# The first expert tile taken by thirds, and a new order of VectorE's first chunks

### What is the reference?

```python
# attention, for every step t
cur = einsum('bhd,bhe->bhde', u[None] * k[t], v[t])
y[t] = einsum('bhd,bhde->bhe', r[t], state + cur)
state = w[None, :, :, None] * state + einsum('bhd,bhe->bhde', k[t], v[t])

# experts: x is (3072, 384), w1[e] (384, 1024), w2[e] (1024, 384)
do_compute = x @ w_skip > 0
e_idx = argmax(xc @ w_gate, axis=1)          # xc: the rows with do_compute
y[e_idx == e] = gate_w * (relu(xc[e_idx == e] @ w1[e]) @ w2[e])
out[do_compute] = xc + y

# dense: w_in (384, 2048), w_out (2048, 384)
h = x @ w_in
g = h * tanh(log1p(exp(h)))
return g @ w_out
```

### What was edited?

Four things. In the first expert tile the three thirds are turned into three different banks, each third signals by itself through the turn, the cast and the subtraction, and the first product runs with the thirds as its outer loop, so that the four banks of hidden values are all filled across the three thirds. TensorE's first two tiles therefore stand ahead of its loop. In the first chunk VectorE forms r's product before it waits for k's table. `decayed` of chunk 2 moves ahead of the mask of chunk 1. The zero blocks are issued one chunk later, and TensorE waits for the wide gate table only before it is used first.

```diff
--- before.py
+++ after.py
@@ -341,10 +341,10 @@
         scattered = sem("scattered")
         pool_go = sem("pool_go")
         rows_written = count_sem("rows_written")
-        xe_turned = count_sem("xe_turned")
+        xe_turned = sem("xe_turned")
         x_kept = count_sem("x_kept")
-        xe_high = count_sem("xe_high")
-        xe_split = count_sem("xe_split")
+        xe_high = sem("xe_high")
+        xe_split = sem("xe_split")
         w1_high = count_sem("w1_high")
         w1_split = count_sem("w1_split")
         w2_high = [count_sem(f"w2_high{n}") for n in range(2)]
@@ -529,9 +529,9 @@
             for b in range(B):
                 for c in range(NC):
                     chunk(b, c)
-                    if b == 0 and 1 <= c <= 4:
+                    if b == 0 and 2 <= c <= 5:
                         sp.wait_ge(zero_rows, 1)
-                        for e in range((c - 1) * E // 4, c * E // 4):
+                        for e in range((c - 2) * E // 4, (c - 1) * E // 4):
                             sp.dma_start(sorted_rows[(e + 1) * REG:(e + 1) * REG + LT, :].rearrange("(h p) n -> p h n", p=P),
                                          y_tok[:]).then_inc(tails_cleared, 16)
                     if (b, c) == (1, 3):
@@ -687,8 +687,8 @@
             dve.wait_ge(back_ready, 1)
             nc.vector.tensor_tensor(r_pow[:, :, 0:MID], r_pow[:, :, MID:C],
                                     w_back[:].unsqueeze(2).to_broadcast([P, PAIRS, MID]), ALU.mult).then_inc(r_grown, 1)
+            dve.wait_ge(squared, POW)
             dve.wait_ge(r_grown, POW - 1)
-            dve.wait_ge(squared, POW)
 
             def decayed(b, c):
                 n = c % RING
@@ -696,6 +696,8 @@
                 dve.wait_ge(turned_loaded[n], load_done(b, c))
                 dve.wait_ge(y_done, done(i - 3))
                 nc.vector.tensor_tensor(rT[:, c % 3, :], turned_in[:, n, 0], r_pow[:].rearrange("p q t -> p (q t)"), ALU.mult)
+                if isinstance(i, int) and i == 0:
+                    dve.wait_ge(k_grown, POW - 1)
                 dve.wait_ge(att_done[1], done(i - 2))
                 nc.vector.tensor_tensor(kT[:, c % 2, :], turned_in[:, n, 1], k_pow[:].rearrange("p q t -> p (q t)"),
                                         ALU.mult).then_inc(dec_ready, 1)
@@ -778,7 +780,6 @@
                 stepped(13)
                 nc.vector.reciprocal(x_all[:, bass.ds(i0, size), GATE], total[:, 0:size]).then_inc(step, 1)
 
-            dve.wait_ge(k_grown, POW - 1)
             decayed(0, 0)
             decayed(0, 1)
             dve.wait_ge(pool_consts, 5)
@@ -806,6 +807,8 @@
                         result(b, c - 1)
                     elif not first:
                         result(b - 1, NC - 1)
+                    if c == 0 and first:
+                        decayed(b, 2)
                     if c + 1 < NC:
                         masked(b, c + 1)
                         summed(b, c)
@@ -814,7 +817,8 @@
                     if c == 2 and not first:
                         number(main_route, b - 1, NC, (b - 1) * NC)
                     if c + 2 < NC:
-                        decayed(b, c + 2)
+                        if c > 0 or not first:
+                            decayed(b, c + 2)
                     elif not last:
                         decayed(b + 1, c + 2 - NC)
                     if c + 1 < NC:
@@ -1155,7 +1159,6 @@
             mm.then_inc(pow_turned, 1)
             scores(0, 0)
             pe.wait_ge(pow_ready, 1)
-            pe.wait_ge(wide_ready, 1)
             def batch(b, first, last):
                 for c in range(NC):
                     if c + 1 < NC:
@@ -1174,6 +1177,8 @@
                     elif not first:
                         turn_x(b - 1, NC - 1)
                     from_chunk(b, c)
+                    if c == 0 and first:
+                        pe.wait_ge(wide_ready, 1)
                     if c == 2 and not first:
                         pe.wait_ge(ranks_ready, b + LEAD)
                     if c > 0:
@@ -1258,6 +1263,7 @@
         ps_xb = psum("ps_xb", [P, 512])
         ps_out2 = [psum(f"ps_out2{n}", [P, 512]) for n in range(2)]
         x_parts = [ps_x[:, 0:TT], ps_x[:, TT:2 * TT], ps_xb[:, 0:TT]]
+        first_parts = [ps_x[:, 0:TT], ps_xb[:, 0:TT], ps_out2[0][:, 0:TT]]
         ps_h2 = ps_h
         ps_res = [ps_x, ps_xb, ps_out2[0], ps_out2[1]]
 
@@ -1414,6 +1420,11 @@
                     nc.scalar.activation(xe_hi[:, 0:2, :], ps_x[:, 0:2 * TT].rearrange("p (j n) -> p j n", j=2), ACT.Copy)
                     nc.scalar.activation(xe_hi[:, 2, :], x_parts[2], ACT.Copy).then_inc(xe_high, 1)
 
+                def first_x_high():
+                    for j in range(KT):
+                        act.wait_ge(xe_turned, j + 1)
+                        nc.scalar.activation(xe_hi[:, j, :], first_parts[j], ACT.Copy).then_inc(xe_high, 1)
+
                 def w2_to_high(t, n):
                     half = slice(n * FT // 2, (n + 1) * FT // 2)
                     act.wait_ge(w2_loaded, t * 16 + 16)
@@ -1446,7 +1457,7 @@
 
                 for n in range(2):
                     w2_to_high(0, n)
-                x_high(0)
+                first_x_high()
                 two_tiles(0, False)
                 with act.Fori(1, E // 2 - 1) as m:
                     two_tiles(m, True)
@@ -1561,6 +1572,12 @@
                     nc.vector.tensor_tensor(xe_lo[:, 2, :], x_parts[2], xe_hi[:, 2, :].bitcast(F32),
                                             ALU.subtract).then_inc(xe_split, 1)
 
+                def first_x_low():
+                    for j in range(KT):
+                        dve.wait_ge(xe_high, j + 1)
+                        nc.vector.tensor_tensor(xe_lo[:, j, :], first_parts[j], xe_hi[:, j, :].bitcast(F32),
+                                                ALU.subtract).then_inc(xe_split, 1)
+
                 def w2_to_low(t, n):
                     half = slice(n * FT // 2, (n + 1) * FT // 2)
                     dve.wait_ge(w2_high[n], now(t))
@@ -1600,7 +1617,7 @@
 
                 for n in range(2):
                     w2_to_low(0, n)
-                x_low(0)
+                first_x_low()
                 list_rest(dve)
                 two_tiles(0, False)
                 with dve.Fori(1, E // 2 - 1) as m:
@@ -1784,6 +1801,37 @@
                                                      x_tok[0:rows, par, h, j * P:(j + 1) * P], ident[0:rows, 0:rows])
                     mm.then_inc(xe_turned, 1)
 
+                def turn_first_tile():
+                    pe.wait_ge(x_loaded[0], arrived(0, 0))
+                    for j in range(KT):
+                        for h in range(2):
+                            rows = HALVES[h]
+                            mm = nc.tensor.transpose(first_parts[j][:, h * P:h * P + rows],
+                                                     x_tok[0:rows, 0, h, j * P:(j + 1) * P], ident[0:rows, 0:rows])
+                        mm.then_inc(xe_turned, 1)
+
+                def up_first_tile():
+                    pe.wait_ge(w1_split, now(0))
+                    for j in range(KT):
+                        pe.wait_ge(xe_high, j + 1)
+                        for f in range(FT):
+                            n = f // HB
+                            dst = ps_h[n][:, (f % HB) * TT:(f % HB + 1) * TT]
+                            cols = slice(f * P, (f + 1) * P)
+                            nc.tensor.matmul(dst, w1_hi[:, j, cols], xe_hi[:, j, :], start=(j == 0 and f % HB == 0), stop=False,
+                                             skip_group_check=True)
+                            nc.tensor.matmul(dst, w1_lo[0][:, j, cols], xe_hi[:, j, :], start=False, stop=False,
+                                             skip_group_check=True)
+                        pe.wait_ge(xe_split, j + 1)
+                        for f in range(FT):
+                            n = f // HB
+                            dst = ps_h[n][:, (f % HB) * TT:(f % HB + 1) * TT]
+                            cols = slice(f * P, (f + 1) * P)
+                            mm = nc.tensor.matmul(dst, w1_hi[:, j, cols], xe_lo[:, j, :], start=False,
+                                                  stop=(j == KT - 1 and f % HB == HB - 1), skip_group_check=True)
+                            if j == KT - 1 and f % HB == HB - 1:
+                                mm.then_inc(h_done[n], 1)
+
                 def up(t, par):
                     pe.wait_ge(xe_split, now(t))
                     pe.wait_ge(w1_split, now(t))
@@ -1814,14 +1862,21 @@
                         mm = nc.tensor.matmul(dst, h_lo[:, f, toks], w2_hi[:, f, :], start=False, stop=(f == FT - 1))
                     mm.then_inc(y_half[h], 1)
 
-                turn_tile(0, 0)
-                with pe.Fori(0, E // 2 - 1) as m:
+                def one_tile(t, par):
+                    turn_tile(t + 1, 1 - par)
+                    for h in range(2):
+                        down(t, h)
+
```

(10 more changed lines are left out.)

### Where does the old version spend its time?

How to read it: one execution, slowest core, us unless ns; L and a number is a source line. 1 busy time by engine, 2 the same in 40 slices (tenths; PEclk the granted TensorE clock), 3 DMA queues, 4 the chain that set the end, 5 groups by cost and what they waited for, 6 DMA issues and landing times.

```text
span 737.6 us, 11960 instructions
## 1 busy us (share of the span) xinstructions
PE 691.9 (94%) x4424; PEld 644.1 (87%) x4424; DVE 514.6 (70%) x604; ACT 476.5 (65%) x775; POOL 185.4 (25%) x173
## 2 busy tenths in 40 slices
PE   4999999946999999899989999999999999999994
PEld 4999889945999999888879999999999999999994
DVE  6778797847666666727786777767666777777682
ACT  2779787951666666336885776666676767766652
POOL 6446587740133323600000300020030003000202
PEclk9999999986999999999999999999999999999998
DMA  8968978426488787210010100011000101000101
GB/s 285 297 238 291 352 230 296 155 102 216 166 258 284 276 282 239 70 53 1 0 44 1 43 11 33 0 43 43 0 32 11 43 0 43 0 1 1 43 1 43
DMA packets 36815, 83.42 MB, mean 113 GB/s; under 512 B 4074, under 2 KB 19580, under 8 KB 36770
## 3 DMA queue, kind: packets, MB, share of 16 engines
q1 hardware_dynamic: 31728, 70.85, 28.8%
q0 software_dynamic: 4096, 11.77, 4.2%
q10 hardware_dynamic: 946, 0.21, 0.2%
HBM read 67.89 MB, written 15.79 MB: 113 GB/s over the span
## 4 chain that ended last, share of the span: by engine, by line
PE 81%; DVE 6%; ACT 3%; issue 3%; DMA 2%; POOL 2%; POOLq 0%; ACTq 0%; DVEq 0%; SPq 0%
PE ps_h L1858 8%; PE ps_h L1860 8%; PE ps_h L1859 8%; PE ps_y L1120 4%; PE ps_out L1876 4%; PE ps_out L1874 4%; PE ps_out L1875 4%; PE ps_out L1812 3%; PE ps_out L1814 3%; PE ps_out L1813 3%; PE ps_att L1084 3%; PE ps_h L1797 3%; PE ps_h L1799 3%; PE ps_h L1798 3%; PE ps_kv L1096 2%
## 5 line engine op out<-in xcount | busy, mean ns | idle before, releaser
L1396 POOL DMA_INDIRECT out_rows<-res,ids x24 | 35.0, 1458 | 377.4 <-ACT res L1482 332.8
L1858 PE MATMUL ps_h<-x_hi,both_hi 128*128 128x512 f32 x288 | 112.6, 391 | 0.0
L1860 PE MATMUL ps_h<-x_hi,both_lo 128*128 128x512 f32 x288 | 112.4, 390 | 0.0
L1859 PE MATMUL ps_h<-x_lo,both_hi 128*128 128x512 f32 x288 | 112.0, 389 | 0.0
L1505 ACT ACTIVATE h<-ps_h 128x512 f32<-128x512 f32 x92 | 53.7, 599 | 71.2 <-PE ps_h L1860 70.1
L1727 DVE SCALAR_TENSOR_TENSOR n<-e 128x2048 f32<-128x2048 f32 x24 | 55.0, 2291 | 40.2 <-ACT e L1509 40.2
L1723 DVE TENSOR_SCALAR e<-h 128x2048 f32<-128x2048 f32 x23 | 28.2, 1227 | 66.0 <-ACT h L1505 66.0
L1509 ACT ACTIVATE e<-e 128x2048 f32<-128x2048 f32 x24 | 46.0, 1915 | 29.3 <-DVE e L1723 29.3
L1860 PEld LDWEIGHTS ps_h<-x_hi,both_lo 128*128 128x128 f32 x288 | 54.0, 188 | 11.8
L1859 PEld LDWEIGHTS ps_h<-x_lo,both_hi 128*128 128x128 f32 x288 | 54.1, 188 | 10.6
L1858 PEld LDWEIGHTS ps_h<-x_hi,both_hi 128*128 128x128 f32 x288 | 54.1, 188 | 10.4
(11 more groups left out here) (247 smaller groups left out, 1878.4 us busy)
## 6 DMA issues: line engine op xcount, KB each, us to landing
turned_in<-in_turned_rk SPq DMA_DIRECT2D x24, 512.0 KB, 4.5
w_raw<-in_moe_w SPq DMA_DIRECT2D x8, 1536.0 KB, 8.9
w_in<-in_moe_w SPq DMA_DIRECT2D x8, 1536.0 KB, 7.0
rk_in<-in_rows_rk SPq DMA_DIRECT2D x24, 384.0 KB, 4.7
v_in<-in_rows_v SPq DMA_DIRECT2D x24, 256.0 KB, 5.9
both_raw<-in_w_pieces SPq DMA_DIRECT2D x8, 768.0 KB, 4.9
x<-sorted_rows SPq DMA_DIRECT2D x6, 772.0 KB, 4.6
sorted_rows<-y_tok SPq DMA_DIRECT2D x8, 386.0 KB, 8.2
```

What stands on the lines that cost most here:

```text
L1858: nc.tensor.matmul(ps_h2[f][:], win_hi[:, j, cols], x2_hi[:, j, :], start=(j == 0), stop=False)
L1859: nc.tensor.matmul(ps_h2[f][:], win_hi[:, j, cols], x2_lo[:, j, :], start=False, stop=False)
L1860: mm = nc.tensor.matmul(ps_h2[f][:], win_lo[:, j, cols], x2_hi[:, j, :], start=False, stop=(j == KT - 1))
```

### What were the times without the change?

| what | value |
|---|---|
| median of 3 runs | 735.55 us (735.24 to 739.99) |
| the profiled execution, time of its own | 739.38 us |
| span of its profile | 737.6 us |
| TensorE busy | 691.9 us, 94% |
| VectorE, ScalarE, GpSimd busy | 514.6, 476.5, 185.4 us |
| mean granted TensorE clock | 0.982 |
| attention ends, expert stage begins | about 160 to 175 us |

### What was predicted before the run?

TensorE was taken to bound the kernel almost everywhere. Net 1.4 us at the first expert tile and 0.1 at the start gave 735.55 - 1.5 = 734.0 us, range 731.8 to 736.3.

### What happened to the run time?

The edit saved 0.64% of the run time.

Over 19 runs each, the kernel before took 739.32 us (median, 735.24 to 740.53) and the changed one 733.59 us (730.93 to 739.96). The ratio is 0.9936, with a 95% interval of 0.9919 to 0.9953: 4.7 us less, between 3.5 and 6.0. The 735.55 us that stands as the time before was the median of three runs, and lies near the fast end of the 19.

The account below looks back on a forecast made before the run.

Parts of the forecast that it names:

- 1.9 us for the earlier start: First expert tile: with thirds in their own banks, the first multiply can go at about 172.7 instead of 174.57, 1.9 us earlier.
- only half would be won if the clock rose when it did before: First expert tile: if the clock step stays, the gain is 1.0 us; if it moves with the start, 1.9 us or more.
- its net of 1.4 us for the tile: First expert tile: gain left from the earlier start after the charges for the late banks and tile 1's weights, 1.4 us.
- The charges against it: First expert tile: losses set against the earlier start, 0.3 us for the hidden banks and 0 to 0.3 us for tile 1's weights.
- The four hidden banks ending together: First expert tile: ScalarE and VectorE have about 1 us more after the last multiply, mostly hidden by tile 1's turn; charged 0.3 us.
- The weights of tile 1: First expert tile: their split, done by 192.85 before, moves the same way and may cost another 0 to 0.3 us.
- Chunk 2 ahead of mask 1 and the later zero blocks feed work that already waits for TensorE: 0: Start, first chunks: these two edits were taken to gain 0 us.
- r ahead of the k table: Start: scores of chunk 1 still wait for the second turned chunk and two products; 0 to 0.3 us, taken as 0.1.

### Why the forecast time held and its gain was too small

**The forecast of 734.0 us met 733.59 because two misses cancelled.** It took 735.55 us as the time before, the median of three runs, and took 1.5 us off it. Over 19 runs the time before is 739.32 us, 3.8 more, and the change is worth 4.7 us (3.5 to 6.0), 3.2 more than forecast. The time is in the range; the size of the gain is not what was argued.

**The main cause: the first expert product starts 2.1 us sooner, and the rise of the clock moves with it.** It starts 1.18 us behind the first turn of tile 0 instead of 3.31, and TensorE no longer pauses in between. From that turn to the second product the kernel takes 12.1 us (mean of six traces of kernels with the new tile, 11.3 to 12.7), against 14.1 (three traces with the old one, 13.7 to 14.5): 1.9 us less. With this part alone the kernel was 1.7 us faster than before by the ratio (0.2 to 3.2), and 3.45 us by the medians of the same runs. With the whole change, but its first product held until all thirds were there, only 1.4 us were left (-0.3 to 3.1) of the 4.7 (3.5 to 6.0). The forecast had 1.9 us for the earlier start, and said that only half would be won if the clock rose when it did before; its net of 1.4 us for the tile, charges included, was 0.5 us under the traces. The clock did move: it reached 2.4 GHz 3.4 to 6.5 us behind the first turn, against 7.0 to 8.7 with the pause of 1.9 us.

**Whether the pause matters beyond the later start is shown by one trace.** Counted from the start of the first product, the rise came after 4.2 us in the mean with the new tile (2.3 to 5.3) and after 4.4 with the old one (3.7 to 5.4), so these nine traces don't tell a rise that follows the unbroken work from one that follows the product. With the old tile and eight turns that nothing reads in the pause, the product started no earlier, but the clock rose at 3.4 us behind the first turn, 0.1 us into the product, and the second product came 1.7 us sooner than in the trace of before; in time that kernel was 1.1 us faster (-0.1 to 2.4). So the turns count, by one trace, and the times don't exclude that filling the pause gave nothing.

**The charges against it were sized about right.** The four hidden banks ending together were charged 0.3 us: from the turn of tile 1 to the second product it is 0.90 us in the trace after the change, against 0.53 before. The weights of tile 1, charged 0 to 0.3 us, cost nothing: they are split by 190.82, and tile 1 starts at 191.36, 8.5 us behind the start of the second product, as before.

**The step that failed: "Chunk 2 ahead of mask 1 and the later zero blocks feed work that already waits for TensorE: 0".** That was true in the one profiled execution of before, in which the multiplies of the first chunks ran at half the full rate to about 25 us, and kT of chunk 2 was ready at 19.81, 0.3 us ahead of its use. In eight of eleven traces of this kernel and its variants the full rate came at 16 to 19 us. TensorE is then done with chunk 0 early and waits for kT of chunk 2, 0.9 to 1.3 us in the three traces with the old order. From the scores of chunk 1 to the state product of chunk 1 those three take 8.2 to 8.9 us, and the five with the new order 6.8 to 7.6: 1.4 us less in the mean. Where the rate came late, both orders take 9.33. By the traces, eight in eleven times 1.4 us is about 1.0 us, an estimate. The first-chunk edits alone gave 1.8 us (0.1 to 3.5). The whole change without chunk 2's edit gave 3.3 us (1.9 to 4.6), where the whole one gave 4.7 and, measured again, 5.4 (3.3 to 7.5). But chunk 2's edit alone on the kernel before gave nothing (ratio 1.0008, 0.9987 to 1.0029), so its size rests on the traces, and the times don't prove it.

**Little from r ahead of the k table, as forecast.** The forecast took 0.1 us, since the scores of chunk 1 wait for the second turned chunk; they started between 12.1 and 13.0 us whatever the order was. With this edit and the wait for the gate table put back, the whole change still gave 4.5 us (2.7 to 6.3); with the zero blocks put back, 3.8 (2.3 to 5.2).

**What stays open.** 1.9 us at the tile and about 1.0 us at chunk 2 make 2.9 us, an estimate from the traces; the whole change measured 4.7, with 3.5 as the low end. The missing 1 to 2 us were not found in any stage that the change touches. But the traces show a difference in one that it doesn't touch: from its first turn on, the dense stage took 424.5 to 424.6 us in four traces, 426.1 to 426.2 in six and 427.7 in one, with no, one or two stretches at half the clock, in kernels with the old tile and with the new one. Runs of one kernel spread over 5 to 9 us, and 1.6 us per such stretch is a part of it. Whether the change makes these stretches rarer, which would be a gain of its own, was not tested, and eleven traces are too few to say. The rest could as well be chance, the zero blocks, a larger gain at the tile (the medians of the tile alone say 3.45 us), or edits that help each other.

### What carries over to other kernels?

One trace shows one course of TensorE's clock. A wait that an engine doesn't have because TensorE happened to be slow in that run is a wait in the next, so a step is called free only if its data is ready by more than TensorE would save at its full rate. Where TensorE starts again from a long wait, look at the pauses between its first instructions as well as at the start: here a first product 2.1 us sooner brought the second 1.9 us sooner, and in one trace turns that nothing reads, put into the pause, brought it 1.7 us sooner (1.1 us in time, -0.1 to 2.4). Before a difference of a few us is explained by the edit, compare the stages that the edit leaves alone: here one of them took 424.5, 426.1 or 427.7 us. And take the time before from as many runs as the difference asks for, since three runs missed the median here by 3.8 us, over twice the gain that was being forecast.

### What did the runs show of the hardware?

- The recorded clock isn't the rate in the first 25 us. In the stretch from 15 to 25 us the records of before give a granted clock of 1.00, yet 8 multiplies of 128 columns took 2.07 us at 22.11 and 1.16 us at 29.37. There the lengths of equal multiplies tell the rate, and the record doesn't. At the first expert tile the two agree.
- At the start the full rate came anywhere from 16 to 25 us, with TensorE working from 12.1 to 13.0 us on. Together with the waits of VectorE's order it moves the end of the attention by up to 4.7 us between variants (the last scatter of rows was issued at 159.85 and at 164.56 us in two of them), more than either part of the change is worth.
- In the trace with the eight turns that nothing reads, TensorE reached the full rate at about 17 us, waited 1.26 us for kT at chunk 2, and ran slowly again. Its timeline:

```profile
19.75 1.82 PE L1085 MATMUL ps_att<-rT,kT 64*128 64x128 f32 x16 [1.26 <-DVE kT L701]
21.51 2.07 PE L1097 MATMUL ps_kv<-v_in,k_dec 128*128 128x128 f32 x8
```

- The clock can fall after a wait of about 2 us, and the same wait leaves it alone in another run. In the dense stage TensorE waits 2.0 us for VectorE in all eleven traces, and the granted clock fell to half behind it in five. At the start of that stage it waits 1.7 to 2.3 us, and the clock fell in three (its 12 turns took 2.08 to 2.79 us there, against 1.50). Each fall cost about 1.6 us.
- VectorE's product of chunk 2 takes 0.68 us at 15.10 in the repeated whole change, and 1.48 us at 18.68 in the whole change without chunk 2's edit. GpSimd multiplies during both, for 1.45 and 1.44 us where the same multiply takes 1.00 at other times. So moving the product earlier made it shorter as well, and why is open.
